# Reordered opening of a chunked delta-rule attention with two split feed-forward layers

## What was changed

It changes the order of round 0 and of the merge with tile 0. The low parts of the first layer's weights go from VectorE to GpSimd, in four parts each. `mask` (the VectorE half of `Q 0`) and `norm` become steps of their own. `X 1, K 4, T 1, K 5` replaces `X 1, T 1, K 4, K 5`. The chain of round 1 is merged between steps 17 and 29 in place of 16 and 31 (the four steps for weights are gone from that list). The first tile's x is loaded in two halves of 256 columns, its low part from ScalarE's queue; later tiles' x in six pieces, one per part and 128 rows. `Q 0`, `S 0` and `S 1` use the banks of `hid`. The last layer's output is copied by ScalarE and VectorE in turn, each bank as it ends. Left out below are declarations of semaphores and small changes of counts.

```diff
-        QF = 4
+        QF = W_PARTS = 4
         wo_v = w_out.rearrange("(f p) m -> p f m", p=P)
...
             more = r + 1 < NR
-            out = [("X", r), ("T", r)]
             if r:
+                out = [("X", r), ("T", r)]
                 out += [("K", 2 * r + 2), ("K", 2 * r + 3), ("root", r + 1)] if more else []
+                if r == 1:
+                    out[1], out[2] = out[2], out[1]
                 for s in (2 * r, 2 * r + 1):
...
                 return out
-            return out + [("lo", 0), ("V", 0), ("K", 2), ("lo", 1), ("Y", 0), ("S", 0), ("Q", 1), ("R", 1), ("lo", 2),
-                          ("K", 3), ("root", 1), ("V", 1), ("Y", 1), ("S", 1)]
+            return [("X", 0), ("lo", 0), ("lo", 1), ("lo", 2), ("T", 0), ("mask", 0), ("K", 2), ("V", 0), ("K", 3), ("Y", 0),
+                    ("S", 0), ("Q", 1), ("R", 1), ("V", 1), ("root", 1), ("Y", 1), ("norm", 1), ("S", 1)]
...
-        plan = [("K", 0), ("K", 1), ("root", 0), ("Q", 0)] + chain(0) + [("x", 0)]
+        plan = [("K", 0), ("K", 1), ("root", 0), ("norm", 0), ("Q", 0)] + chain(0) + [("x", 0)]
         for t in range(NR):
             steps = feed(t)
-            if t == 0:
-                for i, n in ((3, 3), (9, 4), (15, 5), (21, 6)):
-                    steps.insert(i, ("lo", n))
             if t + 1 < NR:
-                begin, end = (16, 31) if t == 0 else (2, 27)
+                begin, end = (17, 29) if t == 0 else (2, 27)
                 steps = merged(steps, chain(t + 1), begin, end) + [("x", t + 1)]
...
         BANKS, BEFORE = {}, {}
-        ring = [w for w in plan if w[0] in ON_PE and w not in (("K", 2), ("K", 3))]
+        ring = [w for w in plan if w[0] in ON_PE and w not in (("Q", 0), ("K", 2), ("K", 3), ("S", 0), ("S", 1))]
         for i, w in enumerate(ring):
...
         BANKS["K", 2] = BANKS["K", 3] = (acc[0], acc[1])
+        BANKS["Q", 0] = BANKS["S", 0] = BANKS["S", 1] = (hid[0], hid[1])
...
                         pe = max(pe, ve)
-                    pe += us[what] * (2 if i < 2 and what not in "HP" else 1)
+                    pe += 2.5 if w == ("X", 0) else us[what] * (2 if i < 2 and what not in "HP" else 1)
                 if what == "root":
                     flush(i, ("gather", 2))
-                    todo += [("norm", i, 0, 3.2)] + inverse_work(i)
-                    free["norm", i, 0] = max(pe, ve) + 1.0
+                    todo += [("norm", i, 0, 3.2)] * (i > 1) + inverse_work(i)
+                    free["norm" if i > 1 else "inv", i, 0] = max(pe, ve) + 1.0
                 elif what == "K" and i % 2 == 1:
...
                 for g in range(NG):
-                    for src, dst, done in ((y_hi, yh_v, yh_set), (y_lo, yl_v, yl_set)):
+                    for src, dst, done in ((y_hi, yh_v, yh_set), (y_lo, yl_v, yl_set))[:1 if s < 2 else 2]:
                         sp.wait_ge(done, 2 * s + g + 1)
...
                                          src[rows, g].bitcast(F32).rearrange("d (n b) t -> d n (b t)", b=NB)
-                                         ).then_inc(st_y, 16)
+                                         ).then_inc(st_y if s > 1 else st_y0[0], 16)
...
+            def x_first(j):
+                sp.wait_ge(st_y0[0], N_ST // 2 * (j + 1))
+                cols = slice(NG * P * j, NG * P * j + NG * P)
+                sp.dma_start(x_hi[:, :, cols].bitcast(F32), xh_v[:, :, cols]).then_inc(ld_x0, 16)
             def x_load(t):
-                sp.wait_ge(st_y, N_ST * 2 * (t + 1))
-                if t:
-                    sp.wait_ge(h_p, NF * t)
+                sp.wait_ge(st_y, N_ST * 2 * t)
+                sp.wait_ge(h_p, NF * t)
                 cols = slice(t * TT_, t * TT_ + TT_)
-                sp.dma_start(x_hi[:, :, :].bitcast(F32), xh_v[:, :, cols]).then_inc(ld_x, 16)
-                sp.dma_start(x_lo[:, :, :].bitcast(F32), xl_v[:, :, cols]).then_inc(ld_x, 16)
+                for k in range(KM):
+                    sp.dma_start(x_hi[:, k, :].bitcast(F32), xh_v[:, k, cols]).then_inc(ld_x[k], 16)
+                    sp.dma_start(x_lo[:, k, :].bitcast(F32), xl_v[:, k, cols]).then_inc(ld_x[k], 16)
...
             def out_store(t):
-                sp.wait_ge(yo_set, t * NSUB + NSUB)
                 res = x_out[:, :].rearrange("p (s m) -> p s m", s=NSUB)
                 for s in range(NSUB):
+                    sp.wait_ge(yo_set[s % 2], NSUB // 2 * t + s // 2 + 1)
                     j, g = s // 2, s % 2
...
                 elif what == "Y":
-                    if i + 2 < NS:
+                    if i > 1 and i + 2 < NS:
                         qb_load(i + 2)
                     y_store(i)
-                elif what == "x":
+                    if i < 2:
+                        x_first(i)
+                    if i == 1:
+                        sp.wait_ge(ld_x0, 64)
+                        qb_load(2)
+                        qb_load(3)
+                elif what == "x" and i:
                     x_load(i)
                 elif what == "weights2" and i == 0:
-                    sp.wait_ge(st_y, N_ST * NS)
+                    sp.wait_ge(st_y, N_ST * (NS - 2))
                     sp.wait_ge(s_set, 2 * NS)
...
                 pool.wait_ge(ld_bv, 16 * s + 16)
-                pool.wait_ge(nmx_set, r + 1)
+                pool.wait_ge(inv_step, N_INV * (r + 1))
                 b = nmx[:, r % 2, UJ * j:UJ * j + UJ].rearrange("p (u o) -> p u o", o=1)
...
                 nc.gpsimd.tensor_tensor(v, v, b.to_broadcast([P, UJ, D]), ALU.mult).then_inc(bv_set, 1)
...
+            def weights(n):
+                src, raw, hi, lo = pieces[n]
+                pool.wait_ge(w_hi_set, n + 1)
+                for part in range(W_PARTS):
+                    if n < KM:
+                        at = slice(FF // W_PARTS * part, FF // W_PARTS * (part + 1))
+                        to, a, b = lo[:, at], raw[:, at], hi[:, at]
+                    else:
+                        to, a, b = lo[:, part, :], raw[:, part, :], hi[:, part, :]
+                    nc.gpsimd.tensor_tensor(to, a, b.bitcast(F32), ALU.subtract).then_inc(w_lo_set, 1)
...
             for what, i in plan:
-                if what == "Q" and i == 0:
-                    scaled_values(0)
-                elif what == "S" and i + 1 < NS:
+                if what == "X":
+                    scaled_values(2 * i)
+                elif what == "S" and i % 2 == 0:
                     scaled_values(i + 1)
+                    if i == 0:
+                        for n in range(KM, NW):
+                            weights(n)
+                elif what == "lo":
+                    weights(i)
                 elif what == "H" and i % NF < 2:
...
+            def y_stored(s):
...
+                if 1 <= s <= 2:
+                    ae.wait_ge(st_y0[0], N_ST // 2 * s)
+                elif s:
+                    ae.wait_ge(st_y, N_ST * (s - 2))
...
+            def low_first(s):
+                yl_v = x1_lo.rearrange("(n x d) c -> x d n c", x=2, d=D)
+                for g in range(NG):
+                    at = NG * P * s + P * g
+                    ae.wait_ge(yl_set, 2 * s + g + 1)
+                    for e in range(2):
+                        nc.scalar.dma_start(yl_v[(e + g) % 2][:, :, at:at + P],
+                                            y_lo[CK * e:CK * e + D, g].bitcast(F32).rearrange("d (n b) t -> d n (b t)", b=NB)
+                                            ).then_inc(st_y0[1], 16)
+                ae.wait_ge(st_y0[1], N_ST // 2 * (s + 1))
+                cols = slice(NG * P * s, NG * P * s + NG * P)
+                xl_v = x1_lo.rearrange("(k p) c -> p k c", p=P)
+                nc.scalar.dma_start(x_lo[:, :, cols].bitcast(F32), xl_v[:, :, cols]).then_inc(ld_x0, 16)
...
             def result_high(s):
-                if s:
-                    ae.wait_ge(st_y, N_ST * s)
+                y_stored(s)
                 for g in range(NG):
...
                     result_high(i)
+                elif what == "S" and i < 2:
+                    low_first(i)
                 elif what == "weights2":
...
                 if i >= 2:
-                    ae.wait_ge(acc2_p, i - 1)
+                    ae.wait_ge(acc2_p, NSUB * (i - 1))
                 copy(act_hi[:, i % 2, :], act[:, i % 2, :]).then_inc(hh_set, 1)
             def output(t):
-                ae.wait_ge(acc2_p, NF2 * t + NF2)
                 if t:
...
                     ae.wait_ge(st_x2, 16 * NR)
-                for s in range(NSUB):
-                    copy(x_out[:, DM * s:DM * s + DM], acc2[s][:, 0:DM]).then_inc(yo_set, 1)
+                for s in range(0, NSUB, 2):
+                    ae.wait_ge(acc2_p, NSUB * (NF2 * t + NF2 - 1) + s + 1)
+                    copy(x_out[:, DM * s:DM * s + DM], acc2[s][:, 0:DM]).then_inc(yo_set[0], 1)
...
             def result_low(s):
-                if s:
-                    ve.wait_ge(st_y, N_ST * s)
+                if 1 <= s <= 2:
+                    ve.wait_ge(st_y0[1], N_ST // 2 * s)
```

(62 more changed lines are left out.)

## The program it belongs to

```python
k_n = k / (norm(k) + 1e-6)
for t in range(S):
    y[:, :, t] = q[:, :, t] @ state
    v_old = state^T k_n[:, :, t]
    state = state + beta[:, :, t] * outer(k_n[:, :, t], v[:, :, t] - v_old)
x = y, as [3072, 384]
x = square(relu(x @ w_in)) @ w_out                # 384 -> 2048 -> 384
out = max(x @ w1, x @ w2, x @ w3) @ w_out2        # 384 -> 768 -> 384
```

## Baseline

| what | us |
|---|---|
| median of 3 runs | 949.21 (944.28 to 950.31) |
| profiled execution | 947.5, span 945.7 |
| PE busy | 856.3 (91%) |
| DVE busy | 467.0 (49%) |
| ACT busy | 324.7 (34%) |
| POOL busy | 157.2 (17%) |
| mean granted TensorE clock | 0.977 of full |

### Profiler output for the unedited kernel

The page is one execution under the profiler, slowest core; times in us unless marked ns, Lnnn a source line. Parts: engine busy times, 40 slices in busy tenths (PEclk is TensorE's granted clock), DMA queues, the critical chain, the costliest instruction groups (busy, mean ns, idle before and its releaser), DMA issues.

```text
span 945.7 us, 22265 instructions
## 1 busy us (share of the span) xinstructions
PE 856.3 (91%) x9916; PEld 716.7 (76%) x9916; DVE 467.0 (49%) x641; ACT 324.7 (34%) x535; POOL 157.2 (17%) x114
## 2 busy tenths in 40 slices
PE   3055598999999999999999999999999999999996
PEld 3054487788877878788878887888888888888885
DVE  5985996884886288538831111213223232323221
ACT  3321243345434443443343345642121212221211
POOL 1000231232332132213222223330000000000000
PEclk9997798999999999999999999999999999999998
DMA  9415301451225132403230218002020202010001
GB/s 285 137 46 146 96 2 43 128 169 35 80 61 167 35 99 73 134 19 103 80 124 19 69 38 320 12 1 100 1 67 1 67 1 53 15 31 3 17 18 33
DMA packets 46384, 69.21 MB, mean 73 GB/s; under 512 B 4560, under 2 KB 29008, under 8 KB 45904
## 3 DMA queue, kind: packets, MB, share of 16 engines
q1 hardware_dynamic: 46288, 67.78, 24.0%
HBM read 48.89 MB, written 18.87 MB: 72 GB/s over the span
## 4 chain that ended last, share of the span: by engine, by line
PE 85%; DVE 6%; DMA 4%; issue 2%; SPq 1%; ACT 1%; POOL 1%; POOLq 0%; ACTq 0%; DVEq 0%
PE att L830 31%; PE hid L830 28%; PE acc L830 25%; DMA x_lo<-x_lo_scratch 2%; DVE gb L619 1%; POOL act_lo L434 1%; SPq L335 1%; DMA ka<-in_k_t 1%; DMA w_raw<-in_w 1%; DVE rw L662 1%; DVE tb L666 1%; DVE rw L691 1%; DMA x_lo_scratch<-y_lo 0%; DVE tt L712 0%; ACT act_hi L450 0%
## 5 line engine op out<-in xcount | busy, mean ns | idle before, releaser
L434 POOL TENSOR_TENSOR act_lo<-act,act_hi 128x512 fp32r<-128x512 f32 x96 | 136.6, 1423 | 383.7 <-ACT act_hi L450 383.7
L450 ACT ACTIVATE act_hi<-act 128x512 fp32r<-128x512 f32 x132 | 83.3, 631 | 247.8 <-DVE act L818 143.7
L830 PE MATMUL hid<-x_hi,w_in_hi 128*128 128x512 f32 x288 | 118.6, 412 | 13.3 <-DMA x_lo<-x_lo_scratch 13.3
L830 PE MATMUL acc<-act_hi,w_out_hi 128*128 128x512 f32 x288 | 117.1, 407 | 1.7 <-POOL act_lo L434 1.1
L830 PE MATMUL hid<-x_lo,w_in_hi 128*128 128x512 f32 x288 | 114.9, 399 | 0.0
L830 PE MATMUL hid<-x_hi,w_in_lo 128*128 128x512 f32 x288 | 114.5, 398 | 0.0
L830 PE MATMUL acc<-act_hi,w_out_lo 128*128 128x512 f32 x288 | 112.5, 391 | 0.0
L830 PE MATMUL acc<-act_lo,w_out_hi 128*128 128x512 f32 x288 | 112.4, 390 | 0.0
L818 DVE TENSOR_TENSOR act<-att,act 128x512 f32<-128x512 f32 x54 | 37.3, 692 | 141.7 <-PE att L830 141.7
L509 ACT ACTIVATE act<-hid 128x512 f32<-128x512 f32 x96 | 57.4, 597 | 140.1 <-PE hid L830 137.5
L830 PEld LDWEIGHTS hid<-x_hi,w_in_hi 128*128 128x128 f32 x288 | 55.5, 193 | 27.7 <-DMA x_lo<-x_lo_scratch 15.2
(11 more groups left out here) (115 smaller groups left out, 1461.4 us busy)
## 6 DMA issues: line engine op xcount, KB each, us to landing
kb<-in_k_t SPq DMA_DIRECT2D x24, 192.0 KB, 3.3
qb<-in_q_t SPq DMA_DIRECT2D x24, 192.0 KB, 3.4
bv<-in_v_tok SPq DMA_DIRECT2D x12, 384.0 KB, 3.1
kn<-in_k_tok SPq DMA_DIRECT2D x12, 384.0 KB, 3.3
x_hi_scratch<-y_hi SPq DMA_DIRECT2D x48, 96.0 KB, 2.5
x_lo_scratch<-y_lo SPq DMA_DIRECT2D x48, 96.0 KB, 2.2
x_hi<-x_hi_scratch SPq DMA_DIRECT2D x6, 768.0 KB, 4.4
x_lo<-x_lo_scratch SPq DMA_DIRECT2D x6, 768.0 KB, 6.0
```

What stands on the lines that cost most here:

```text
L434: nc.gpsimd.tensor_tensor(act_lo[:, i % 2, :], act[:, i % 2, :], act_hi[:, i % 2, :].bitcast(F32), ALU.subtract).then_inc(gl_set, 1)
L450: return nc.scalar.activation(dst, src, ACT.Copy, scale=scale)
L830: return nc.tensor.matmul(dst, lhsT, rhs, start=start, stop=stop)
```

## Timing with the edit

Run time went down by 1.1%.

The changed kernel took 937.41 us (median of 4 runs, 933.52 to 938.0) against 947.73 us (4 runs) for the kernel before in the same session: a ratio of 0.9885, 95% interval 0.9841 to 0.9929. It is faster, by about half of what was forecast, and outside the forecast range.

What follows compares the result with a forecast made beforehand. TensorE was taken to set the end, so time could come only from the opening, first-tile gaps and the tail: 949.2 - 15 (opening) - 7 (`K 5`) - 2.5 (tail) + 2 (late x) = about 926.5 us, range 920 to 935.

Steps and rivals of the forecast that it cites:

- round 1's chain is packed into fewer steps and ends nearer to the next tile: 2 us lost: Merge with tile 0: round 1's chain ends nearer the next tile, so the load of x can come late; 2 us lost.
- the opening, forecast at 15 us: Before the first `hid` product at 105.3 us: less VectorE work, mask moved, shorter waits and a halved x load save 15 us.
- The stretch behind the right side of chunk 1, 6.5 us: Opening, 76.6 to 84.6 us: a low weight part and three gathers leave VectorE's path before chunk 1's values are copied; 6.5 us.
- Half the load on two queues, 6 us: Opening, last `y_lo` to the x load's end, 13.7 us: half that load on two queues takes 7.5 us; 6 us saved.
- 2.8 us for the mask and shorter waits up to there: Opening: chunk 0's mask leaves the front of the inverse, 1.3 us, and waits get shorter, 1.5 us.
- The load of `K 5`, 7 us: First merged tile: `T 1` and two feed-forward steps hide a 5.6 us load wait and the slower products behind it; 7 us.
- The tail, 2.5 us: Kernel's end: two engines copy each bank as it ends, so the store issues start 2.5 us earlier.
- GpSimd is no limit: Opening: GpSimd's 28 weight parts need about 40 us from 53 us on; the first `act_lo` is due near 96.
- the way to a slower kernel: VectorE and GpSimd block each other, first `acc` product waits until 126 us; about 960 us; slower by over 1%: 0.02.

## Looking back

### Why the direction was right and the size was wrong

The forecast was 926.5 us (920 to 935); the measured time was 937.4 against 947.7, a ratio of 0.9885.

**The cause of the measured gain** is the opening: the first product of the first feed-forward layer starts at 95.5 us, where it started at 105.3. The opening took 9.8 us less in the profiled execution (12.4 us less in that of the kernel with only the merge window put back, whose opening is the same). Two stretches carry it. Between the right side of chunk 1 and the copy of its values VectorE and ScalarE no longer put a low weight part, three gathers and a root: 9.1 us became 3.2. With the low parts of w_in back on VectorE and the root back in front, that stretch was 7.2 us and the ratio to the kernel before rose from 0.9885 to 0.9956, with intervals that touch. That is 7 us of the change's net gain of about 11; by the medians it is 3 us. And from the last low part of the result to the landed x it takes 8.8 us where it took 13.7; with tile 0's x stored from one queue and loaded whole it took 12.0 us and the ratio was 0.9911, a move within the two intervals. The tail adds 2.6 us by the traces; no run undid it alone.

**The cause of the miss** is the step "round 1's chain is packed into fewer steps and ends nearer to the next tile: 2 us lost". Its mechanism was right and its size was not. The steps of round 1's chain are spread over a window of the product steps of tile 0. With that window put back from steps 17 to 29 to steps 13 to 27, and nothing else touched, the kernel took 927.1 us, ratio 0.9803: the window had given back 0.8%, about 8 us. With 17 to 29 the last result of round 1 comes behind the last hidden product of tile 0. The load of tile 1's x, which needs both, goes out at 194.3 us, 11.5 us behind that product; with the window back it goes out 0.1 us behind it (183.33 and 183.41). TensorE stands for 4.6 us and then runs its first 27 products in 9.0 us in place of 6.1. The forecast gave no working for its 2 us: neither the 8 us from the end of round 1's last result `Y 3` (186.35) to its landed stores (194.29) nor the clock after a wait stands in it. This step is 6 of the 12 us between the forecast gain (22.7 us) and the measured one (10.9 us by the ratio). The rest is in the opening, forecast at 15 us where 9.8 to 12.4 came, and in the keys of `K 5`, forecast at 7 us; both are taken up below.

The price of the clock was in the profile before: the nine products behind a wait took 4.05 us in place of 2.27. In the changed kernel the granted clock was 0.77 of full from 200 to 210 us, right behind the wait, and 1.00 from 210 on. The two levels are 1.2 and 2.4 GHz:

```profile
200.00:210.00 10.00, 10.00 (x35) 7.45 (x34) 8.55 (x5) 4.97 (x8) 2.59 (x2) 0.77 0.34 125
210.00:230.00 20.00, 20.00 (x442) 16.42 (x441) 7.30 (x6) 9.65 (x16) 5.67 (x5) 1.00 0.09 22
```

(Window in us, its length, busy us of TensorE, of its weight loads, of VectorE, ScalarE and GpSimd, granted clock, DMA share, GB/s.) The Trainium skill, "TensorE: Matmul & The Clock Gate", section "What's actually happening", says that the default state is throttled and that activity releases it; the trace agrees, at 0.77 behind the wait and 1.00 after some dense work.

Step by step:
- *The stretch behind the right side of chunk 1, 6.5 us*: 5.8 us came. Right. Putting the root in front alone moved the ratio only to 0.9898, within its uncertainty, so the order alone was not resolved; both parts undone together moved it to 0.9956, where the two intervals only touch.
- *Half the load on two queues, 6 us*: 4.9 us by the traces (13.7 to 8.8), 3.2 us when that part was undone; over-sized by 1 to 3 us. The landing of the stores did not get shorter (2.54 us; it was 2.04, and 2.1 to 4.4 in the other kernels), and a load of half the bytes took 4.1 us, where 7.9 had been measured.
- *2.8 us for the mask and shorter waits up to there*: the inverse does end 1.8 us sooner (its transposed rows start at 49.55, 51.36 before). But VectorE now has two transposes between the copies of `X 0` and those of `T 0`, and `V 0` starts only 0.7 us sooner (62.29, 62.95). The products of `K 3` (64.39 to 67.28) then stand in front of `Y 0`. The right side of chunk 1 began at 77.0 us in the profiled execution, later than the 75.6 of before; the six kernels of the other runs, whose opening up to there is the same or nearly so, had it between 73.7 and 75.2. So this term is 0.3 to 1.8 us in place of 2.8, and the profiled execution was a late one. Moving `K 3` behind the state of chunk 0 left the ratio at 0.9884.
- *The load of `K 5`, 7 us*: the load hides, as forecast, but the time did not come. The 5.6 us are no wait of TensorE: from the end of `K 4` (148.98) to the start of `K 5` (153.26) it is 4.3 us in the kernel before, 5.6 only from `K 4`'s start, and a project step runs in it. TensorE stood for 2.1 us, and 0.8 us behind `K 5`; the lower clock behind it (0.59 from 155 to 158.6 us) cost 1.4 us in `Q 2` (3.39 against 2.01) and 1.8 us in the nine products (4.05 against 2.27), 6.1 us in all. In the changed kernel these are gone, but VectorE's three gathers (6.0 us from 148.5 on) come in front of the mask of `Q 2`, and TensorE waits 1.55 us ahead of `R 2` and 1.27 us behind it, with nine products at 4.07 us: 4.6 us that the forecast put at nothing. With the old order of `T 1` and `K 4` and the rest as changed, the time was the same (ratio 0.9887).
- *The tail, 2.5 us*: 8.65 us from the last product's end to the end became 6.01. Right, by the traces.
- *GpSimd is no limit*: right, and the way to a slower kernel (VectorE and GpSimd hold each other up, 2.6 us a part) did not come. A 128x512 weight part took 1.24 us (six in 7.41 us), a 128x384 part 0.97 (seven in 6.77 us), the last of the 28 ended at 84.1 us, and the first `act_lo` ran at 101.4, when its input came.
- *Left out of the sum*: the loads of x in six pieces also serve tiles 2 to 5. Between the 28th product of tile 1 and the last product the kernel before took 725.1 us (731.2 less 6.1) and the changed one 721.2 (730.2 less 9.0), and the one wait for x of 1.9 us in that stretch is gone, with the slow products behind it (the kernel before, then the changed one, first products of tile 4):

```profile
482.29 8.04 PE hid L830 x27
```

```profile
476.45 6.13 PE hid L890 x27
```

These two make 3.8 us of the 3.9. That the six pieces are what removed the wait is not shown, as no run undid them alone. An over-counted load of `K 5` and this uncounted gain of 4 us nearly cancel. So it is partly luck that the kernel with the window back took 927.1 us, next to the forecast of 926.5.

### What to carry to other kernels

When a chain of small steps is merged into a dense stream, place its last step by what hangs on it: count from its end the issue, the landing and the load, not only the products that are left. A wait in a chain of waits is time between two events; the idle time of the engine must be read beside it, as other work may run there. And a wait ahead of dense products can cost twice, once itself and once in the clock behind it. One line can take back much of a change: the merge window cost about 8 of the 19 us that the rest of this change gave.

### What the runs showed of the hardware

The same wait did not always cost the clock. In the changed kernel the idle 1.55 and 1.27 us around `R 2` were followed by a clock of 0.50 to 0.55 from 158 to 164 us; with the old order of `T 1` and `K 4` the same two waits (1.51 and 1.27 us) left it at 1.00, and the nine products behind took 2.27 us in place of 4.07. Rows of the granted clock by stretch (the clock is the third figure from the end), the changed kernel and then the one with the old order:

```profile
158.00:160.00 2.00, 2.00 (x65) 1.91 (x62) 1.83 (x8) 0.14 (x1) 0.00 (x0) 0.50 0.55 162
160.00:164.00 4.00, 4.00 (x25) 2.74 (x28) 2.74 (x7) 0.81 (x3) 0.00 (x0) 0.55 0.36 98
```

```profile
158.00:160.00 2.00, 1.63 (x66) 1.54 (x67) 1.82 (x9) 0.37 (x1) 0.00 (x0) 1.00 0.43 127
160.00:164.00 4.00, 4.00 (x138) 3.29 (x137) 3.79 (x4) 1.30 (x4) 1.42 (x2) 1.00 0.48 139
```

So a sum by one trace can be off by about 2 us at each such place.

VectorE's product of two operands from SBUF took 2.52 us in the kernel before and 1.23 us in the changed one, for the same 128x1024. Timeline of before, GpSimd and VectorE, and then of after:

```profile
19.95 1.48 POOL L428 TENSOR_TENSOR bv<-bv,nmx 128x768 f32<-128x768 f32 x1 [16.73 <-DVE nmx L639]
...
19.98 2.52 DVE L643 TENSOR_TENSOR prod<-rdb 128x1024 f32<-128x1024 f32 x1
```

```profile
19.48 1.23 DVE L695 TENSOR_TENSOR prod<-rdb 128x1024 f32<-128x1024 f32 x1
```

In the kernel before GpSimd's scaling of the values began 0.03 us ahead of it; the change lets it wait for the end of the inverse. This 1.3 us of the opening was a gain that the forecast had not named. The Trainium skill, "SBUF — State Buffer", section "SBUF: two separate sides", says that VectorE with two SBUF inputs and a GpSimd operation that reads SBUF take one pair of ports as a lock and that the later one fully blocks. The trace agrees: the difference of 1.29 us is close to GpSimd's 1.48. The same pair met once more in the kernel before, at 101.5 us (GpSimd 0.05 us ahead), and the product took 2.51 us; in its other four rounds, and in all six of the changed kernel, it took 1.23. VectorE's 32x1024 transposes, which read one operand, beside the weight parts on GpSimd took as long as without them (2.19 and 2.17 us).
